# Moving one expert matrix in the load queue: from behind the third pair's values to behind the fourth pair's keys

## What was changed

Only the order of issues on SyncE differs. Matrix 0 was issued behind the values of the third pair (i = 2), ahead of that pair's queries and of the keys of the fourth pair (i = 3). It is now issued behind the keys of the fourth pair and one load of queries, directly ahead of matrix 2 and of the fourth pair's values. Everything else is issued in the order of before.

```diff
@@ -730,10 +730,13 @@
                 for u in range(PIECES):
                     load_kv(0, i, u)
                 load_q(i - 1, 1)
-                load_matrix((EXPERTS - 1, 2)[i - 2])
+                load_matrix((EXPERTS - 1, 0)[i - 2])
+                if i == PAIRS - 1:
+                    load_matrix(2)
                 for u in range(PIECES):
                     load_kv(1, i, u)
-                load_matrix((0, 3)[i - 2])
+                if i == PAIRS - 1:
+                    load_matrix(3)
                 load_q(i, 0)
                 load_q(i, 2)
```

## The program it belongs to

```python
# attention: q, k, v are 8 x 8 x 576 x 64
k_p = k.reshape(B, H, Sp, 8, D).mean(axis=3)      # 72 pooled keys
v_p = v.reshape(B, H, Sp, 8, D).mean(axis=3)
attn = softmax(scale * q @ k_p.T)
x = (attn @ v_p), as 4608 x 512
# experts: phi 512 x 32, w1 8 x 512 x 1024, w2 8 x 1024 x 512
logits = x @ phi
slot_input = softmax(logits, axis 0).T @ x         # 8 experts x 4 slots
slot_out[e] = relu(slot_input[e] @ w1[e]) @ w2[e]
x = softmax(logits, axis 1) @ slot_out
# block: w_in 512 x 2048, w_out 2048 x 512
r = relu(x @ w_in);  out = (s * r * r + b) @ w_out
```

## Where the time went without the edit

| what | value |
|---|---|
| median of 3 runs | 641.27 us (638.09 to 641.34) |
| profiled execution | 642.19 us, span 640.4 us |
| busy in the span | TensorE 96%, VectorE 75%, ScalarE 69%, GpSimd 19% |
| moved by DMA, 80 to 96 us | 253 GB/s |
| moved by DMA, 96 to 112 us | 395 GB/s |
| moved by DMA, 116 to 124 us | 45 and 13 GB/s in two stretches of 4 us |
| granted TensorE clock, 92 to 96 us | 0.63 (1.00 in the stretches of 4 us from 48 to 88 us and from 96 to 132 us) |

### Its profile

How to read it: one execution, slowest core, us unless ns; L and a number is a source line. 1 busy time by engine, 2 the same in 40 slices (tenths; PEclk the granted TensorE clock), 3 DMA queues, 4 the chain that set the end, 5 groups by cost and what they waited for, 6 DMA issues and landing times.

```text
span 640.4 us, 16526 instructions
## 1 busy us (share of the span) xinstructions
PE 617.4 (96%) x6373; PEld 536.4 (84%) x6373; DVE 482.9 (75%) x803; ACT 444.1 (69%) x746; POOL 124.0 (19%) x126
## 2 busy tenths in 40 slices
PE   7799989999999999999999999999999999999996
PEld 6577667766644358899999999999999999999996
DVE  5888666656647568886778888878888888888876
ACT  2488767776512289986777777777777777777772
POOL 4787886722210020004000000000000000000001
PEclk9699989989999999999999999999999999999999
DMA  9968989693579950001000000000000000000001
GB/s 334 327 199 318 328 253 395 189 364 138 222 301 429 412 216 2 0 1 67 18 17 34 19 33 16 32 17 16 33 16 33 16 33 16 26 23 18 33 18 66
DMA packets 29076, 80.49 MB, mean 126 GB/s; under 512 B 6496, under 2 KB 14688, under 8 KB 27488
## 3 DMA queue, kind: packets, MB, share of 16 engines
q1 hardware_dynamic: 29024, 79.76, 33.7%
HBM read 70.32 MB, written 9.44 MB: 125 GB/s over the span
## 4 chain that ended last, share of the span: by engine, by line
PE 85%; DMA 5%; DVE 3%; POOL 2%; issue 2%; ACT 2%; SPq 0%; DVEq 0%; ACTq 0%; POOLq 0%
PE bank L2154 17%; PE bank L2165 17%; PE bank L2155 17%; PE bank L2059 5%; PE bank L1868 4%; PE bank L1853 2%; DMA kvbuf<-in_k_dram 2%; PE bank L2082 2%; PE bank L1898 2%; PE bank L2089 2%; PE bank L2085 2%; PE bank L1766 2%; PE bank L1995 2%; PE bank L2019 2%; DMA kvbuf<-in_v_dram 2%
## 5 line engine op out<-in xcount | busy, mean ns | idle before, releaser
L1520 DVE TENSOR_TENSOR lo_sb<-a_sb,hi_sb 128x896 fp32r<-128x896 f32 x128 | 140.1, 1094 | 57.1 <-PE bank L2165 55.5
L1122 ACT ACTIVATE hi_sb<-a_sb 128x896 fp32r<-128x896 f32 x128 | 122.2, 955 | 77.1 <-PE bank L2155 74.7
L2155 PE MATMUL bank<-w_lo,hi_sb 128*128 128x256 f32 x381 | 96.9, 283 | 0.0
L2154 PE MATMUL bank<-w_hi,hi_sb 128*128 128x256 f32 x381 | 96.9, 283 | 0.0
L1107 ACT ACTIVATE a_sb<-r_sb 128x512 f32<-128x512 f32 x144 | 91.1, 632 | 6.4
L2165 PE MATMUL bank<-w_hi,lo_sb 128*128 128x256 f32 x381 | 87.1, 283 | 0.0
L1100 ACT ACTIVATE r_sb<-bank 128x512 f32<-128x512 f32 x144 | 83.6, 581 | 0.1
L2154 PEld LDWEIGHTS bank<-w_hi,hi_sb 128*128 128x128 f32 x381 | 73.1, 192 | 0.0
L2155 PEld LDWEIGHTS bank<-w_lo,hi_sb 128*128 128x128 f32 x381 | 73.1, 192 | 0.0
L883 POOL TENSOR_TENSOR pu_sb<-pu_sb,logits 128x256 f32<-128x256 f32 x1 | 0.7, 738 | 334.5 <-DVE x_sb L1578 334.5
L2154 PE MATMUL bank<-t_early,hi_sb 128*128 128x256 f32 x256 | 64.2, 283 | 0.0
(11 more groups left out here) (215 smaller groups left out, 1302.4 us busy)
## 6 DMA issues: line engine op xcount, KB each, us to landing
early_third<-in_moe_w_dram SPq DMA_DIRECT2D x5, 2048.0 KB, 11.6
kvbuf<-in_k_dram SPq DMA_DIRECT2D x12, 768.0 KB, 6.0
kvbuf<-in_v_dram SPq DMA_DIRECT2D x12, 768.0 KB, 5.9
out_dram<-o_sb SPq DMA_DIRECT2D x36, 256.0 KB, 2.2
qbuf<-in_q_dram SPq DMA_DIRECT2D x8, 1024.0 KB, 7.9
early<-in_moe_w_dram SPq DMA_DIRECT2D x4, 2048.0 KB, 11.2
late<-in_moe_w_dram SPq DMA_DIRECT2D x3, 2048.0 KB, 13.4
after_last<-in_moe_w_dram SPq DMA_DIRECT2D x2, 2048.0 KB, 9.0
```

Of the source, the lines that this page charges most:

```text
L1122: act.activation(hi_sb[:, n % 2, :], a_sb[:, n % ARING, P:2 * CH], ACT.Copy).then_inc(hi_ready, 1)
L1520: dve.tensor_tensor(lo_sb[:, n % 2, :], a_sb[:, n % ARING, P:2 * CH], hi_sb[:, n % 2, :].bitcast(F32), ALU.subtract).then_inc(lo_ready, 1)
L2154: pe.matmul(acc, hi, rhs_hi, start=(k == 0 and (at == AT1 or at % 2 == 1)), stop=False, skip_group_check=True)
L2155: last = pe.matmul(acc, hi, rhs_lo, start=False, stop=False, skip_group_check=True)
```

## Forecast, written ahead of the run

TensorE (96% busy) was taken to pace the kernel, with VectorE and GpSimd able to hold it up in attention. The sum was written 641.3 - 3 + 3.5 + about 0.5; forecast 641.8 us, range 637.3 to 644.8.

## Timing with the edit

Change in run time: +0.42%.

The changed kernel takes 641.57 us (median of 20 runs, 640.13 to 645.5), beside 639.42 us for the kernel before in the same comparison (20 runs, 636.65 to 643.23). The ratio is 1.0042 with a 95% interval of 1.0025 to 1.0060: slower by 0.4%, clear of the noise and inside half a per cent (the medians by themselves differ by 2.15 us, 0.34%). The prediction was 641.8 us and "within 0.5%".

A forecast was written before the change was run, and what follows sets the result against it.

The forecast's parts named there:

- within 0.5%: Whole kernel: the changed time stays within 0.5% of the time before, given a chance of 0.56.
- The wait for the keys goes, 3 us gained.: Attention, fourth pair's first keys: without matrix 0 ahead they land 5 to 6 us earlier, VectorE's 3.57 us wait goes.
- The values land 5.4 us later, near 108.5 us.: Attention, fourth pair's values: a further 2.1 MB ahead at 0.39 MB/us moves their landing from an estimated 103.1 us.
- The issue that starts the train of transfers does not move.: SyncE's queue ahead of the fourth pair's values: the issue starting these transfers waits for GpSimd and keeps its time.
- The 3 us are given back and 0.5 us more, with perhaps 1 us for the clock.: TensorE's transposes, at 111.06 us before, wait for GpSimd's addition and normalisation, ending near 111.5 us; another clock dip possible.
- -3, +3.5 and about +0.5: Terms in us added to 641.3: gain at the keys, loss at the values, and a further about 0.5.

## Review

### Why the prediction was right, and where its sum was off

The main cause of the measured 0.4%: the fourth pair's first values now stand behind two expert matrices in place of one. They land at 110.3 us in place of 104.7 us, GpSimd waits 6.83 us for them, TensorE behind it 3.19 us, and the granted clock falls from 1.00 to 0.50 from 112 to 120 us. Two timed runs separate this from the other half of the change. With a matrix moved ahead of the values and nothing taken away ahead of the keys, the kernel took 1.0049 of the time before (1.0023 to 1.0075). With the matrix taken away ahead of the keys and sent at 157.64 us, where the queue of the kernel before is idle, it took 1.0001 (0.9975 to 1.0027). The added half alone makes a loss as large as the whole change's, and of the removed half nothing could be measured, within 1.7 us. That the loss runs by this wait is read from one execution of the changed kernel, near its slowest; how much of the average loss does is not shown.

Point by point:

- *The wait for the keys goes, 3 us gained.* The wait went: VectorE's 3.57 us are 0, in the changed kernel and in five variants that also took the matrix away from the keys. Of the 36 units of work in attention, units 15 to 17 went 1.6 us faster in the changed kernel and 2.1 to 2.4 us faster in the variants, not 3 us, for TensorE then waits 1.4 us for GpSimd there. What the prediction lacked is that the gain does not last: between unit 19 and unit 21 1.1 to 3.4 us of the lead are lost in every one of the six. The kernel before goes through that place without a wait; the others, being ahead, wait 0.59 us for VectorE and 0.3 to 1.0 us for the next block of TensorE's own code, which lands at 97.6 to 98.8 us while the DMA engines are full (share 1.03). In two of them the clock then falls to 0.58 and 0.60 as well. In the trace of the kernel that took 1.0001 the lead is gone by unit 21 in this way, and stays gone until unit 27.
- *The values land 5.4 us later, near 108.5 us.* The difference was right: 5.6 us measured. Both landings were reckoned 1.6 to 1.8 us early, so the values had 0.1 us to spare before the change and not the 1.7 us that the prediction left them. Issue and landing follow the bytes ahead in the queue. The Trainium skill, "DMA: Bandwidth & Descriptors", section "Queues, rings and completion order", says that each DMA engine takes its descriptors in ring order; the trace agrees, 2.1 MB more ahead at about 400 GB/s and 5.6 us later.
- *The issue that starts the train of transfers does not move.* Right: 89.25 us for the queries, 89.62 us before.
- *The 3 us are given back and 0.5 us more, with perhaps 1 us for the clock.* These are the mis-sized terms. The transposes that were to start 0.5 us later than before start 2.31 us later (113.37 us in place of 111.06 us). In the traces the wait costs 7.15 us from unit 22 to unit 24 (from 0.87 us ahead to 6.28 us behind), of which 3.19 us are TensorE's wait and the other 4.0 us work at half the clock. With ten spare matmuls, 2.5 us long, laid into that wait, the clock stayed at 1.00 and the same two units cost 2.5 us. That kernel measured 1.0013 (0.9989 to 1.0036), which lies lower than the change's 1.0042 (1.0025 to 1.0060) but overlaps it, so what the clock costs on average stays open.
- *What came back.* Of the 6.28 us that the changed kernel is behind at unit 24, 3.2 us return later, at places where the kernel before has waits for code of its own. It waits 1.10 us at 133.5 us, with the clock at 0.58 from 136 to 140 us, and 1.21 us at 156.2 us. The changed kernel has the first wait without the fall of the clock, and not the second. Such waits differ from execution to execution: the block at 133.5 us cost 1.10 us there, 3.89 us and 4.39 us in two variants and nothing in a third.

So the sign and the size class were right: a gain at the keys that is given back at the values. The size was not: the medians differ by 2.15 us (641.57 against 639.42 us), and the forecast of 641.8 us lies 0.5 us over its starting point. The prediction's own terms, -3, +3.5 and about +0.5, come to +1.0 and 642.3 us, so the last one is not in the number. In the traces the loss is 2.31 us at the transposes (0.5 us forecast), plus 4.0 us for the clock (0.5 to 1 us forecast), less 3.2 us that come back (nothing forecast): 3.05 us at the end of attention. That 641.8 us is so near to the measured 641.57 us is luck in part: it started from 641.27 us, the median of three runs, where 20 runs gave 639.42 us, and two of its errors, the clock and what comes back, point opposite ways.

The first explanation after the result was incomplete as well. It said that the loss would vanish with the values' wait. Two kernels in which that wait was down to 0.6 us, because the matrix or its neighbour went out behind the values, still took 1.0043 (1.0013 to 1.0073) and 1.0036 (1.0008 to 1.0063). There the 2.1 MB filled the DMA engines from 116 to 120 us (share 1.05 and 1.10, beside 0.32 before and 0.07 with the matrix sent at 157.64 us). TensorE waited 1.38 and 1.65 us for its code near 120 us, the granted clock fell (0.57 in one stretch of 4 us of the first, 0.64 and 0.51 in two of the second), and 3.2 and 4.9 us went between unit 24 and unit 27. With the queue idle at that place there was neither wait nor loss. The packet with that code began at 120.56 and 118.54 us in these two, beside 117.30 us before and 117.33 us with the queue idle, while TensorE was level with the kernel before to 0.14 us in the first of the two and with the queue idle, and 2.0 us ahead in the second. So the code came late where the engines were busy; what held its packet up inside them is not shown.

### What to carry to other kernels

When a transfer is moved in a queue, follow the train behind its new place to the next consumer and ask whether that consumer stands in program order ahead of something that the pacing engine needs; a lead won earlier is swallowed there if the train's start does not move with it. Such a wait may cost more than its length: here 3.19 us of it were followed by half the clock, which cost 4.0 us more, while 0.99 us in the kernel with a matrix moved ahead of the values, and nothing taken from ahead of the keys, left the clock at 1.00. And a stretch in which the queue is seen idle may be one in which an engine fetches its code: bytes moved there were not free here, while with the same bytes sent at 157.64 us no loss could be measured.

### What the runs showed of the hardware

- TensorE's program comes in blocks of 256 instructions through the DMA engines (36 packets of 16 KB on the instruction queue; of two waits ten blocks apart the second has the tenth packet behind that of the first), and waits at their borders were up to 4.39 us long while data transfers were under way. The Trainium skill, "Runtime: NRT & Kernel Launch", section "Instruction fetch mechanics", gives the same 16 KiB blocks of 256 instructions and calls the crossing "mostly hidden"; here single crossings cost up to 4.39 us.
- Short waits can be followed by half the clock, and their length does not tell when. At one place, near 98 us, waits of 0.59 and 0.62 us (matrix 0 sent at 157.64 us) and of 0.59 and 1.00 us (matrix 0 sent at 111.06 us) were followed by a granted clock of 0.60 and 0.58 from 100 to 104 us, while 0.59 and 0.89 us (ten spare matmuls later on) left it at 1.00.
- The kernel in which ten spare matmuls lay in the wait, with the clock at 1.00 through it, had the narrowest times: 640.5 to 642.76 us in twelve runs, beside 637.89 to 646.73 us in twelve runs of the kernel with matrix 0 sent at 157.64 us, on the same chip. That the clock is the reason is not shown.
